# Linear attention, expert routing and two fused MLPs in one Trainium2 kernel: a new order of the first tiles and of the weight pieces, a gate of 12 products, a tally over 128 columns

## The chip, the cores and the metric

One core of one Trainium2 chip. The metric is the device time of one execution in microseconds (us). TensorE is called PE here, VectorE DVE, ScalarE ACT, GpSimd POOL, SyncE SP.

## The reference

Three layers follow one another on 4 batches x 8 heads x 768 positions x 64 features.

1. Linear attention with decay: for each head `state = gamma * state + k_t v_t^T`, `y_t = q_t state / 8`. The result, with the heads side by side, is x, 3072 tokens x 512.
2. A mixture of experts: `logits = x @ w_gate` (8 experts). All 24576 logits are taken in falling order; a token goes to an expert if the token is free and the expert holds fewer than 384. Each expert computes `relu(x w1) w2` on its 384 tokens (512 to 1024 to 512).
3. A second MLP on every token: `elu(x w_in) w_out` (512 to 2048 to 512).

## The kernel before, in words

**Attention, 24 tiles of 128 tokens, six to a batch.** For tile n PE computes `score(n)` (8 products q k, line 418), `attend(n)` (for a tile that does not open a batch, 4 products of the state with the decayed q, line 445, then 8 products of the masked scores with v, line 449), `add_state(n)` (8 products, line 430, not for the tile that closes a batch) and, two tiles behind, `gate(n-2)`. A float32 product is two instructions in the trace, so 8 products of line 418 show as x16. DVE masks the scores (`mask_scores`, line 902), POOL multiplies q and k by their decay (1296, 1308), ACT copies the state and x out of PSUM (714). The logits need nearly float32 accuracy, so x is split into three bf16 parts, high, middle and low, by ACT (`round_high`, `round_middle`) and DVE (`take_rest`, line 889, and `take_low`, line 895). `gate` multiplies high and middle by the first two parts of w_gate side by side (16 columns, line 469), high by the third (8 columns, 471), low by the first (8 columns, 474): 16 products, whose two halves of eight columns `keep_logits` adds with two DVE instructions (880, 881). In tiles 0 and 1 the order on PE is attend, add_state, score of the next tile; from tile 2 on it is score(n+1), gate(n-2), attend(n), add_state(n), so that score(2) and score(3) follow each other directly.

**Beside it** SP loads q, k, v two tiles ahead (four buffers each) and 16 pieces of w_in of 256 KB (`load_w_in`), one in the tiles n with n % 4 != 0 below 22, that is from tile 1 on; ACT and POOL split each into a high and a low part (`split_w_in`, 1313). Load, ACT copy and POOL subtraction belong to the same tile number by `feature_tile(n)`. DVE makes four tables of the q decay (`q_table`, 911) among the first tiles, and in iteration 6 a set of constants for the routing (1226 to 1231), among them `iota_first`, 768 columns.

**Routing.** The 384 best tokens of the next expert to fill are found digit by digit, eight rounds of four bits each. A round compares each token's rest with 16 digits (`masks`), counts per expert (`count`, line 525, or `count_wide`, 537), tells all partitions whether some expert is full (`spread`, 530, or `spread_wide`, 543) and subtracts the digit (`pick`, `pick_wide`). The first expert's rounds run alone, with the transposes of the remaining x tiles between them (459); the rounds of each later expert run inside the slot of the expert before. In a slot's round the counts stand as 128 rows (8 tiles x 16 digits) by 64 columns. `pred_wide` keeps the own columns (1009) and adds them to 8 per row (`tally`, 1012); `spread_wide` adds rows of the same digit with a 0/1 matrix (`same_digit`, 8 columns out); `pick_wide` takes the maximum, compares it, transposes 32x32, adds up and subtracts (1017 to 1021).

**Slots.** After the rounds of the first expert a gather brings its 384 rows; they are transposed (699) and split into high and low float32r parts by ACT (`evacuate_slot`, 842) and DVE (`split_slot`, 1193). A slot is 24 steps: `up` (hidden tile i of 128 features, 12 products, 590 to 592) and `down` (604 to 606, 614 to 616). Round d < 6 of the next expert sits at step d + 2: `count_wide`, `up`, `spread_wide`, `down`. After round 3 the low half of the key is merged in (`to_low_half`, 1027). The last two steps transpose the next expert's rows (571), three products for each quarter of the features, one quarter before and one after `up`. Each engine takes its instructions in the order of the program.

## Time and profile before

| | us |
|---|---|
| median of 3 runs | 999.72 |
| the runs | 999.72, 999.8, 995.4 |
| the profiled execution | 1001.43 |
| its span, first to last instruction | 999.6 |
| PE busy / DVE / ACT / POOL | 978.5 / 614.1 / 520.7 / 376.2 |

The span is 1.8 us shorter than the time of the same execution. Busy time of PE counts a product up to its modelled end, so the chain of waits and the stretches with gaps say more than the share.

### The profile page before, as it was taken

How to read it: one execution, taken by the hardware profiler on the slowest of the kernel's cores; microseconds unless marked ns; L12 is line 12 of the kernel's file. 1: busy time of each engine (PE TensorE's matmuls, PEld its weight loads, DVE VectorE, ACT ScalarE, POOL GpSimd, SP SyncE). 2: the span in 40 equal slices, each digit the busy share in tenths (PEclk: the TensorE clock that was granted, in tenths of full speed). 3: DMA queues.
4: the chain of work that ended last, by engine and by line, in shares of the span. 5: the costliest groups of instructions: out<-in, count | busy, mean ns of one | idle time of the engine just before them, and what ended most of it. 6: DMA issues, size and time to landing. Idle time of an engine off the chain costs nothing.

```text
span 999.6 us, 19133 instructions
## 1 busy us (share of the span) xinstructions
PE 978.5 (98%) x6710; PEld 881.6 (88%) x6710; DVE 614.1 (61%) x1542; ACT 520.7 (52%) x1065; POOL 376.2 (38%) x300
## 2 busy tenths in 40 slices
PE   7999989999999999999999999999999999999997
PEld 6899858989998899888998899899989998899996
DVE  4866766576567756675667656765576566742322
ACT  2667624456445553556355645564455536563653
POOL 3667112243423443243424342444234333434332
PEclk9999999999999999999999999999999999999998
DMA  8888458041004100230005000410041003200000
GB/s 319 311 288 310 153 177 295 1 169 32 31 0 164 35 30 1 81 119 0 31 1 198 0 31 0 168 31 31 0 168 31 31 0 113 86 0 32 1 1 31
DMA packets 33063, 87.65 MB, mean 88 GB/s; under 512 B 2944, under 2 KB 3968, under 8 KB 33024
## 3 DMA queue, kind: packets, MB, share of 16 engines
q1 hardware_dynamic: 29184, 74.54, 20.6%
q0 software_dynamic: 3840, 12.59, 3.9%
q8 instruction: 25, 0.41, 0.2%
q14 instruction: 14, 0.11, 0.0%
HBM read 74.53 MB, written 12.58 MB: 87 GB/s over the span
## 4 chain that ended last, share of the span: by engine, by line
PE 94%; DVE 3%; DMA 1%; issue 1%; ACT 0%; POOL 0%; POOLq 0%; SPq 0%; DVEq 0%
PE bank L590 14%; PE bank L592 13%; PE bank L591 13%; PE bank L616 9%; PE bank L615 9%; PE bank L614 9%; PE bank L604 5%; PE bank L606 5%; PE bank L605 4%; PE bank L449 2%; PE bank L418 2%; PE bank L445 2%; PE bank L459 1%; PE bank L571 1%; PE bank L430 1%
## 5 line engine op out<-in xcount | busy, mean ns | idle before, releaser
L590 PE MATMUL bank<-sb_yTh,sb_w_in_h 128*128 128x384 f32 x512 | 176.9, 346 | 0.0
L592 PE MATMUL bank<-sb_yTh,sb_w_in_l 128*128 128x384 f32 x512 | 172.3, 337 | 0.0
L591 PE MATMUL bank<-sb_yTl,sb_w_in_h 128*128 128x384 f32 x512 | 171.9, 336 | 0.0
L1347 POOL TENSOR_TENSOR sb_wb0l<-sb_w_out_raw,sb_wb0h 128x512 fp32r<-128x512 f32 x64 | 91.0, 1421 | 169.0 <-ACT sb_wb0h L714 169.0
L1347 POOL TENSOR_TENSOR sb_wb1l<-sb_w_out_raw,sb_wb1h 128x512 fp32r<-128x512 f32 x63 | 86.7, 1377 | 179.8 <-ACT sb_wb1h L714 179.7
L1127 DVE SCALAR_TENSOR_TENSOR bank<-bank,sb_h_pos 128x384 f32<-128x384 f32 x128 | 72.2, 564 | 85.4 <-ACT bank L809 82.3
L805 ACT ACTIVATE sb_h_neg<-bank 128x384 f32<-128x384 f32 x128 | 62.7, 489 | 78.1 <-PE bank L592 77.4
L590 PEld LDWEIGHTS bank<-sb_yTh,sb_w_in_h 128*128 128x128 f32 x512 | 96.4, 188 | 2.5
L591 PEld LDWEIGHTS bank<-sb_yTl,sb_w_in_h 128*128 128x128 f32 x512 | 96.3, 188 | 2.4
L592 PEld LDWEIGHTS bank<-sb_yTh,sb_w_in_l 128*128 128x128 f32 x512 | 96.1, 188 | 0.0
L1347 POOL TENSOR_TENSOR sb_wb1l<-sb_w_raw,sb_wb1h 128x512 fp32r<-128x512 f32 x32 | 41.4, 1294 | 91.8 <-ACT sb_wb1h L714 91.8
L1347 POOL TENSOR_TENSOR sb_wb0l<-sb_w_raw,sb_wb0h 128x512 fp32r<-128x512 f32 x32 | 41.3, 1291 | 80.2 <-ACT sb_wb0h L714 80.1
L809 ACT ACTIVATE bank<-sb_h_neg 128x384 f32<-128x384 f32 x128 | 63.5, 496 | 4.0
L806 ACT ACTIVATE sb_h_pos<-bank 128x384 f32<-128x384 f32 x128 | 62.6, 489 | 0.0
L714 ACT ACTIVATE sb_wb0h<-sb_w_out_raw 128x512 fp32r<-128x512 f32 x64 | 40.0, 625 | 13.1 <-PE bank L606 13.1
L1017 DVE TENSOR_REDUCE sb_most<-bank 128x1 f32<-128x8 f32 x56 | 9.2, 165 | 60.3 <-PE bank L543 60.3
L590 PE MATMUL bank<-sb_xTh,sb_wa0h 128*128 128x384 f32 x128 | 45.0, 352 | 0.3 <-DVE sb_xTl L1193 0.3
L590 PE MATMUL bank<-sb_xTh,sb_wa1h 128*128 128x384 f32 x128 | 44.9, 351 | 0.0
L592 PE MATMUL bank<-sb_xTh,sb_wa1l 128*128 128x384 f32 x128 | 43.1, 337 | 0.0
L591 PE MATMUL bank<-sb_xTl,sb_wa1h 128*128 128x384 f32 x128 | 43.0, 336 | 0.0
L592 PE MATMUL bank<-sb_xTh,sb_wa0l 128*128 128x384 f32 x128 | 43.0, 336 | 0.0
L591 PE MATMUL bank<-sb_xTl,sb_wa0h 128*128 128x384 f32 x128 | 42.9, 335 | 0.0
(279 smaller groups left out, 2607.6 us busy)
## 6 DMA issues: line engine op xcount, KB each, us to landing
sb_w_raw<-in_moe_w SPq DMA_DIRECT2D x14, 2048.0 KB, 10.5
sb_qk_in<-in_qk SPq DMA_DIRECT2D x24, 512.0 KB, 6.5
sb_kv_in<-in_kv SPq DMA_DIRECT2D x24, 512.0 KB, 5.4
sb_w_in_raw<-in_w_in SPq DMA_DIRECT2D x16, 256.0 KB, 5.5
sb_w_out_raw<-in_w_out SPq DMA_DIRECT2D x16, 256.0 KB, 10.0
x_rows<-sb_scores SPq DMA_DIRECT2D x12, 256.0 KB, 2.6
sb_w_raw<-in_moe_w SPq DMA_DIRECT2D x4, 512.0 KB, 3.9
sb_w_raw<-in_moe_w SPq DMA_DIRECT2D x2, 1024.0 KB, 8.7
```

What stands on the lines that cost most here:

```text
L590: mm(o, high[:, j, :], a[0][:, j, :], start=(j == 0), stop=False)
L591: mm(o, high[:, j, :], a[1][:, j, :], start=False, stop=False)
L592: last = mm(o, low[:, j, :], a[0][:, j, :], start=False, stop=(j == KT - 1))
L604: mm(o, wb[r][0][:, w], hid[i % 3][0][:, :], start=(i == 0), stop=False)
L614: mm(o, hid[i % 3][0][:, a], wb[r][0][:, :], start=(i == N1), stop=False)
L615: mm(o, hid[i % 3][0][:, a], wb[r][1][:, :], start=False, stop=False)
L616: last = mm(o, hid[i % 3][1][:, a], wb[r][0][:, :], start=False, stop=(i == STEPS - 1))
L805: nc.scalar.activation(h_neg[i % 2][:, :], h, ACT.Relu, scale=-1.0).then_inc(neg_ok, 1)
L806: nc.scalar.activation(h_pos[i % 2][:, :], h, ACT.Relu).then_inc(neg_ok, 1)
L809: nc.scalar.activation(h, h_neg[i % 2][:, :], ACT.Exp, scale=-1.0).then_inc(exp_ok, 1)
L1127: vec.scalar_tensor_tensor(out=h, in0=h, scalar=1.0, in1=h_pos[i % 2][:, :], op0=ALU.subtract, op1=ALU.add).then_inc(elu_ok, 1)
L1347: gp.tensor_tensor(wb[i % 2][1][:, :], raw, wb[i % 2][0][:, :].bitcast(F32), ALU.subtract).then_inc(wb_lo, 1)
```

## The change

Ten edits, in the order of the program: w_gate's three parts lie side by side and `gate` makes 12 products (high by 24 columns, middle by 16, low by 8), which one DVE reduction adds; `FEATURES` moves the w_in pieces to the tiles 4, 5, 7 to 11, 13 to 18, 20, 21 and 19, that is one in every tile from 4 to 21 but 6 and 12; the first q table is loaded ahead of tile 1's q and k; `attend` waits for its masks only behind the state products; PE computes a second warm-up product behind score(0), and up to tile 2 one score at a time; DVE makes the first two q tables before it masks tile 1; the routing constants are spread over the iterations 6 to 9; in the first expert's rounds a dummy product of 128 columns and one transpose move ahead of `spread`; the first `up` takes the high parts first; in the slots the two quarters are transposed together ahead of `up`, and tally and spread become 128 columns wide.

```diff
-SLOT_LINKS = 80
+SLOT_LINKS = 72
-        "same_digit": (s[:, None] % NT == s[None, :] % NT) * 1.0,
+        "digit_of": (s[:, None] % NT == np.arange(NT)[None, :]) * 1.0,
+    RAMP = 3
+    FEATURES = [n for n in range(4, TILES - 2) if n % CPB or n == 3 * CPB]
-        SUMS = slice(320, 320 + E)
+        SUMS = slice(320, 320 + E * NT)
+        TALLY = slice(448, 448 + E)
         def feature_tile(n):
-            return n - n // 4 - 1 if n % 4 and n < TILES - 2 else None
+            return FEATURES.index(n) if n in FEATURES else None
             load_kv(0)
+            sp.dma_start(tables[:, at - n_const:n_tables], consts[:, at:at + DM]).then_inc(q_table_ld, 16)
             load_qk(1)
-            sp.dma_start(tables[:, at - n_const:n_tables], consts[:, at:at + DM]).then_inc(q_table_ld, 16)
             def attend(n):
                 pe.wait_ge(kv_ld[n % LOADS], 16 * (n // LOADS + 1))
-                pe.wait_ge(masked, 2 * (n + 1))
...
                         mm(o[:, at], state[n % 2][:, j, :], q_dec[n % 2][:, at], start=(j == 0), stop=False,
                            skip_group_check=True)
+                pe.wait_ge(masked, 2 * (n + 1))
             def gate(n):
...
-                for part, have in ((high, xt_h), (middle, xt_m)):
+                for part, have, width in ((high, xt_h, 3 * E), (middle, xt_m, 2 * E), (low, xt_l, E)):
                     pe.wait_ge(have, n + 1)
                     for j in range(KT):
-                        mm(bank[6][:, 0:2 * E], part[:, j, :], w_gate_hm[:, j, :], start=(part is high and j == 0), stop=False)
-                for j in range(KT):
-                    mm(bank[6][:, 0:E], high[:, j, :], w_gate_l[:, j, :], start=False, stop=False)
-                pe.wait_ge(xt_l, n + 1)
-                for j in range(KT):
-                    last = mm(bank[6][:, 0:E], low[:, j, :], w_gate_hm[:, j, 0:E], start=False, stop=(j == KT - 1))
+                        last = mm(bank[6][:, 0:width], part[:, j, :], w_gate_parts[:, j, 0:width], ...)
             warm_up(1)
             score(0)
-            for n in range(2):
+            warm_up(1)
+            for n in range(RAMP):
+                if n == RAMP - 1:
+                    pe.wait_ge(gate_ok, 1)
+                    gate(n - 2)
                 attend(n)
                 add_state(n)
                 score(n + 1)
-            for n in range(2, TILES):
+            for n in range(RAMP, TILES):
                 if n < TILES - 1:
                     score(n + 1)
-                mm(bank[6][:, SUMS], same_digit[:, :], tally[:, :], start=True, stop=True).then_inc(bc_done, 1)
+                mm(bank[6][:, SUMS], ones_h[:, :], tally_e[:, :, :].rearrange("p e t -> p (e t)"),
+                   start=True, stop=True).then_inc(bc_done, 1)
+            def up_first():
+                pe.wait_ge(wa_lo, 1)
+                high, low = [part[:, :, :] for part in wa[0]]
+                o = hidden_bank(0)[:, 0:CAP]
+                for j in range(KT):
+                    pe.wait_ge(xT_hi, j + 1)
+                    mm(o, high[:, j, :], xT[0][:, j, :], start=(j == 0), stop=False)
+                    mm(o, low[:, j, :], xT[0][:, j, :], start=False, stop=False)
+                for j in range(KT):
+                    pe.wait_ge(xT_lo, j + 1)
+                    last = mm(o, high[:, j, :], xT[1][:, j, :], start=False, stop=(j == KT - 1))
+                last.then_inc(w1_done, 1)
                     if more and d >= 0:
                         transpose_slot(j + 1, j * (32 * TB) + 16 * TB, d)
+                        transpose_slot(j + 1, None, d + 1)
                     up(g + i, i, j)
-                    if more and d >= 0:
-                        transpose_slot(j + 1, None, d + 1)
                 count(n)
+                keep_clock(1, P)
+                transpose_x(8 + 2 * n, end=1)
                 spread(n)
-                transpose_x(8 + 2 * n)
+                transpose_x(8 + 2 * n, first=1)
                 transpose_x(9 + 2 * n)
-            up(0, 0, 0)
+            up_first()
             def keep_logits(n):
                 dve.wait_ge(lg_done, n + 1)
-                logits = bank[6][:, 0:2 * E]
-                link(vec.tensor_copy(lg_second[:, :], logits[:, E:2 * E]))
-                vec.scalar_tensor_tensor(out=lg[:, n, :], in0=logits[:, 0:E], scalar=0.0,
-                                         in1=lg_second[:, :], op0=ALU.add, op1=ALU.add).then_inc(lg_ev, 1)
+                vec.tensor_reduce(lg[:, n, :], bank[6][:, 0:3 * E].rearrange("p (z e) -> p e z", e=E), AX, ALU.add).then_inc(lg_ev, 1)
             def pred_wide(n):
...
-                    vec.tensor_reduce(tally[:, :], own[:, :, :].rearrange("p c e -> p e c"), AX, ALU.add).then_inc(full_ok, 1)
+                tally = bank[6][:, TALLY]
+                link(vec.tensor_reduce(tally, own[:, :, :].rearrange("p c e -> p e c"), AX, ALU.add))
+                vec.tensor_tensor(tally_e[:, :, :], tally.unsqueeze(2).broadcast_to([P, E, NT]),
+                                  const("digit_of").unsqueeze(1).broadcast_to([P, E, NT]),
+                                  ALU.mult).then_inc(full_ok, 1)
             def pick_wide(n, again=True):
...
-                link(vec.tensor_reduce(most[:, :], bank[6][:, SUMS], AX, ALU.max))
-                link(vec.tensor_scalar(half_ok[:, :], most[:, 0:1].broadcast_to([P, 32]), float(CAP), 0.5, ALU.is_ge, ALU.mult))
-                link(vec.transpose(half_oks[:, :], half_ok[:, :]))
-                link(vec.tensor_reduce(n_digit[:, :], half_oks[:, :], AX, ALU.add))
+                link(vec.tensor_reduce(most[:, :], bank[6][:, SUMS].rearrange("p (e t) -> p t e", e=E), AX, ALU.max))
+                link(vec.tensor_scalar(n_ok[:, :], most[:, :], float(CAP), None, ALU.is_ge, ALU.add, accum_out=n_digit[:, :]))
                 link(vec.tensor_scalar(rest[:, :], rest[:, :], n_digit[:, 0:1], 16.0, ALU.subtract, ALU.mult))
-            mask_scores(1)
             dve.wait_ge(q_table_ld, 16)
             q_table(1)
+            q_table(2)
+            mask_scores(1)
             take_rest(0)
             take_low(0)
-            q_table(2)
             mask_scores(2)
             for n in range(2, TILES):
                 take_rest(n - 1)
-                if n < TILES - 1:
+                if n >= RAMP and n < TILES - 1:
                     mask_scores(n + 1)
                 keep_logits(n - 2)
...
                 take_low(n - 1)
-                if n == 2:
+                if n < RAMP:
+                    mask_scores(n + 1)
                     q_table(3)
-                if n == 3:
+                if n == RAMP:
                     q_table(4)
                 if n == 6:
                     dve.wait_ge(c_ld, 16)
                     vec.memset(ones_b[:, :], 1.0)
-                    vec.tensor_copy(same_digit[:, :], const("same_digit"))
+                    vec.memset(ones_h[:, :], 1.0)
                     vec.memset(free[:, :], 1.0)
-                    vec.tensor_copy(iota_first, const("iota").unsqueeze(2).broadcast_to([P, P, TPG]))
+                if n in (7, 8):
+                    q = slice(P // 2 * (n - 7), P // 2 * (n - 6))
+                    vec.tensor_copy(iota_first[:, q, :], const("iota")[:, q].unsqueeze(2).broadcast_to([P, P // 2, TPG]))
+                if n == 9:
                     vec.tensor_copy(payload[:, :, 0:1].rearrange("p t o -> p (t o)"), const("token"))
                     link(vec.tensor_copy(lower_b[:, :], const("lower")))
```

## Rows read from the trace of the kernel before

**Rows 1.** Busy time by stretch, the slot from 264 us: PE, PEld, DVE, ACT, POOL, clock, DMA share, GB/s.

```profile
264.00:369.70 105.70, 105.69 (x601) 95.81 (x599) 68.87 (x171) 55.44 (x114) 39.09 (x30) 1.00 0.16 55
```

**Rows 2.** Chain that ended last, first 32 us: start, us, what.

```profile
2.30 6.89 DMA sb_kv_in<-in_kv
...
14.07 1.42 issue
15.49 2.04 PE bank L445 x8
...
20.29 2.69 PE bank L418 x32
...
27.70 1.00 PE bank L445 x8
```

**Rows 3.** The same chain over one tile of the middle stretch.

```profile
58.36 1.00 PE bank L445 x8
...
61.94 0.29 PE bank L469 x8
62.23 0.10 PE bank L471 x4
...
62.42 1.00 PE bank L445 x8
```

**Rows 4.** Timeline, 42 to 49 us, DVE and PE: start, us, engine, line, operation, [idle before].

```profile
42.56 1.61 DVE L1229 CAST sb_h_pos<-sb_consts 128x768 f16<-128x768 f32 x1
...
47.48 0.26 PE L469 MATMUL bank<-sb_w_gate_hm,sb_x_part0h 128*128 128x16 bf16 x4 [1.21 <-DVE sb_lg L881]
...
48.51 1.58 PE L445 MATMUL bank<-sb_q_dec,sb_state 128*128 128x128 f32 x8 [0.17 <-issue]
```

**Rows 5.** Busy time by stretch of 4 us, columns as in rows 1.

```profile
76.00:80.00 4.00, 4.00 (x76) 3.69 (x74) 2.72 (x6) 2.89 (x7) 3.44 (x4) 1.00 0.89 264
...
92.00:96.00 4.00, 4.00 (x74) 3.69 (x73) 2.72 (x6) 3.13 (x7) 3.79 (x4) 1.00 1.00 368
```

**Rows 6.** Timeline of a round of the first expert.

```profile
117.19 0.75 PE L525 MATMUL bank<-sb_mask,sb_stand 128*8 128x16 bf16 x24
...
118.20 0.18 PE L530 MATMUL bank<-sb_full,sb_ones_b 8*128 8x16 bf16 x1 [0.26 <-DVE sb_full L996]
118.31 1.09 PE L459 MATMUL bank<-sb_consts,sb_w_out_raw 128*128 128x128 f32 x8
...
118.91 0.70 DVE L983 TENSOR_TENSOR sb_mask<-sb_rest,sb_consts 128x128 bf16<-128x128 f32 x3
```

**Rows 7.** Timeline at the start of the first slot, ACT, DVE and PE.

```profile
150.15 1.64 ACT L714 ACTIVATE sb_xTh<-bank 128x384 fp32r<-128x384 f32 x4 [8.69 <-PE bank L699]
...
150.74 1.95 DVE L1193 TENSOR_TENSOR sb_xTl<-bank,sb_xTh 128x384 fp32r<-128x384 f32 x4 [3.56 <-ACT sb_xTh L714]
151.45 0.41 PE L590 MATMUL bank<-sb_xTh,sb_wa0h 128*128 128x384 f32 x1 [0.25 <-DVE sb_xTl L1193]
```

**Rows 8.** Timeline of rounds 3 and 4 in a slot, DVE.

```profile
279.40 0.56 DVE L983 TENSOR_TENSOR sb_mask<-sb_rest,sb_consts 128x384 bf16<-128x384 f32 x1
...
281.19 0.28 DVE L1012 TENSOR_REDUCE sb_tally<-sb_own 128x8 f16<-128x64 f32 x1
282.62 0.17 DVE L1017 TENSOR_REDUCE sb_most<-bank 128x1 f32<-128x8 f32 x1 [1.15 <-PE bank L543]
...
283.50 0.24 DVE L1021 TENSOR_SCALAR sb_rest<-sb_rest,sb_n_digit 128x24 f32<-128x24 f32 x1
```

**Rows 9.** The same timeline, PE where round 4 begins.

```profile
279.66 0.34 PE L606 MATMUL bank<-sb_hid0h,sb_wb1l 128*128 128x384 f32 x1
280.01 0.26 PE L537 MATMUL bank<-sb_stand,sb_mask 128*128 128x64 bf16 x3
```

**Rows 10.** Timeline of PE around three transposes in a slot.

```profile
243.68 0.49 PE L571 MATMUL bank<-sb_consts,sb_xg 128*128 128x128 f32 x3
243.93 0.42 PE L590 MATMUL bank<-sb_yTh,sb_w_in_h 128*128 128x384 f32 x1
```

More of the change, by code:

```diff
@@ L200, in build @@
         own = sb("own", [P, SET, E])
-        tally = sb("tally", [P, E], F16)
-        same_digit = sb("same_digit", [P, P], F16)
-        most = sb("most", [P, 1])
-        half_ok = sb("half_ok", [P, 32])
-        half_oks = sb("half_oks", [P, 32])
+        tally_e = sb("tally_e", [P, E, NT], F16)
+        ones_h = sb("ones_h", [P, P], F16)
+        most = sb("most", [P, NT])
         n_ok = sb("n_ok", [P, NT])
@@ L452, in attend, with transpose_x @@
                 last.then_inc(av_done, 1)
-            def transpose_x(n):
+            def transpose_x(n, first=0, end=KT):
                 pe.wait_ge(xt_sb, n + 1 if n < TILES - 1 else TILES + 1)
                 wait(pe, x_ev, n - 3)
-                for j in range(KT):
+                for j in range(first, end):
                     last = nc.tensor.transpose(bank[n % 4][:, P * j:P * j + P], x_T[n][:, P * j:P * j + P], const("ident"))
-                last.then_inc(tr_done, 1)
+                if end == KT:
+                    last.then_inc(tr_done, 1)
             def gate(n):
@@ L465, in gate @@
                 high, middle, low = x_parts[n % 2]
-                for part, have in ((high, xt_h), (middle, xt_m)):
+                for part, have, width in ((high, xt_h, 3 * E), (middle, xt_m, 2 * E), (low, xt_l, E)):
                     pe.wait_ge(have, n + 1)
                     for j in range(KT):
-                        mm(bank[6][:, 0:2 * E], part[:, j, :], w_gate_hm[:, j, :], start=(part is high and j == 0), stop=False)
-                for j in range(KT):
-                    mm(bank[6][:, 0:E], high[:, j, :], w_gate_l[:, j, :], start=False, stop=False)
-                pe.wait_ge(xt_l, n + 1)
-                for j in range(KT):
-                    last = mm(bank[6][:, 0:E], low[:, j, :], w_gate_hm[:, j, 0:E], start=False, stop=(j == KT - 1))
+                        last = mm(bank[6][:, 0:width], part[:, j, :], w_gate_parts[:, j, 0:width], start=(part is high and j == 0),
+                                  stop=(part is low and j == KT - 1), skip_group_check=True)
                 last.then_inc(lg_done, 1)
@@ L488, in warm_up, with keep_clock @@
                     mm(bank[4][:, :], state[0][:, 0, :], state[0][:, :, :].rearrange("p j d -> p (j d)"), start=True, stop=True)
-            def keep_clock(times):
+            def keep_clock(times, width=CLOCK):
                 for _ in range(times):
-                    mm(bank[4][:, 0:CLOCK], const("ident"), cst[:, 0:CLOCK], start=True, stop=True)
+                    mm(bank[4][:, 0:width], const("ident"), cst[:, 0:width], start=True, stop=True)
             pe.wait_ge(init_ok, 1)
@@ L1010, in pred_wide @@
                                        const("tile_of").unsqueeze(2).broadcast_to([P, SET, E]), ALU.mult))
-                with nc.allow_low_precision(reason="a tile's count is at most 128, exact in fp16"):
-                    vec.tensor_reduce(tally[:, :], own[:, :, :].rearrange("p c e -> p e c"), AX, ALU.add).then_inc(full_ok, 1)
+                tally = bank[6][:, TALLY]
[3 more added lines that the diff above has]
+                                  ALU.mult).then_inc(full_ok, 1)
             def pick_wide(n, again=True):
                 dve.wait_ge(bc_done, n + 1)
-                link(vec.tensor_reduce(most[:, :], bank[6][:, SUMS], AX, ALU.max))
-                link(vec.tensor_scalar(half_ok[:, :], most[:, 0:1].broadcast_to([P, 32]), float(CAP), 0.5, ALU.is_ge, ALU.mult))
-                link(vec.transpose(half_oks[:, :], half_ok[:, :]))
-                link(vec.tensor_reduce(n_digit[:, :], half_oks[:, :], AX, ALU.add))
+                link(vec.tensor_reduce(most[:, :], bank[6][:, SUMS].rearrange("p (e t) -> p t e", e=E), AX, ALU.max))
+                link(vec.tensor_scalar(n_ok[:, :], most[:, :], float(CAP), None, ALU.is_ge, ALU.add, accum_out=n_digit[:, :]))
                 link(vec.tensor_scalar(rest[:, :], rest[:, :], n_digit[:, 0:1], 16.0, ALU.subtract, ALU.mult))
@@ L1198, in _ @@
             dve.wait_ge(gate_ld, 16)
-            w_high, w_middle = w_gate_hm[:, :, 0:E], w_gate_hm[:, :, E:2 * E]
+            w_high, w_middle, w_low = [w_gate_parts[:, :, E * z:E * z + E] for z in range(3)]
             link(vec.tensor_copy(w_high, w_gate_sb[:, :, :]))
```

13 lines of the change are left out of this document (5 added, 8 removed).

## Prediction

> **What bounds the kernel now.** I read the busy time by stretch first. In a slot of 105.70 us PE is busy for 105.69 [rows 1], and there are eight slots, seven of which carry the next expert's rounds. So for 840 of 1000 us only what PE itself executes, or waits for, counts; DVE, ACT and POOL have room. The first 151 us are another matter, and there I read the chain of waits and, where it leaves PE, the timeline.
>
> At the start the chain runs over the load of tile 0's k and v, which lands at 9.19 [rows 2]. Then it is PE, but slow: the state products of tile 1 take 2.04 us, those of a later tile 1.00 [rows 2, 3]. The first is TensorE's lower level (1.2 GHz), the second the upper (2.4). The 32 score products from 20.29 take 2.69 [rows 2], so the clock rises within them, at about 21.4. Ahead of tile 1's state products PE waits 1.42 us [rows 2], for masks that these products don't use.
>
> From tile 3 on a tile's period is 4.06 us (58.36 to 62.42) without a gap [rows 3]. One place breaks it: in iteration 6 DVE does a cast of 1.61 us and more [rows 4]; the reduction of x is late, then the logits; PE stands 1.21 us, and afterwards its state products take 1.58 us instead of 1.00: it has fallen to the lower level. I date the loss by the starts of the state products: tile 7 at 42.56 in the timeline, tile 10 at 58.36, so 15.8 us for three periods that would take 12.18. Loss 3.6 us. The cast and the products of tile 7 start at the same 42.56 [rows 4].
>
> In a slot one stop stands out: before round 4 the masks end at 279.96, PE's last product of `down` began at 279.66 and the count follows 0.35 us behind it where such a product takes 0.17 to 0.18 of PE's time [rows 8, 9].
>
> **The change, part by part.** The sum is against the profiled execution, 1001.43 us (span 999.6 and 1.8 around it).
>
> *Ramp.* The masks are waited for behind the state products, so these begin at 14.07 instead of 15.49: -1.4 us. The masks end about 1.3 us after the score, the state products take 2.0, so the wait doesn't come back. Two q tables made first cost DVE some 1.7 us before 14.07, when it is idle. With that hole gone, PE works without a stop from 9.2 on. Before, the clock rose some 6 us behind the end of PE's last stop (15.49 to 21.4); the same distance from 9.2 gives about 15. Of the 6 us between, work that took 5.9 takes 2.95: -2.9. Against it: the parts of x of tile 0 must be done before gate(0), and DVE has five pieces of work to each of the tiles 2 and 3 (masks, rest, low, logits, a q table: near 4 us); I put 0.3 us for it. Together **-4.1**. Lower bound -1.4 (the hole alone; the clock rises as late as before). Upper bound -5.8: the second warm-up product fills the time to 8.4, the clock is up when tile 0 starts, and the 4.8 us up to 14.07 shrink as well, down to the landing of tile 1's q and k. The earlier q table lands 0.25 MB earlier and tile 1's q and k as much later (0.7 us, about 11.2); score(1) needs them at about 12, or at 10.7 with the fast clock. No piece of w_in stands in the queue until tile 4, so loads don't bind here.
>
> *Gate.* Four products without a row of their own take 0.10 us [rows 3]; 16 become 12: -0.10 a tile. PE sets the period in four tiles from 3 to 7, thirteen from 10 to 23, and gate(22) precedes transposes that PE does without a stop: 18 x 0.10 = **-1.8**. The wider products (24 columns) stay below the price of a weight load. One DVE instruction of two goes as well, about 0.2 us a tile, off the path.
>
> *Constants.* The 1.61 us cast becomes two of 0.8 us in two iterations, the rest moves to iteration 9. DVE stands idle about 1 us in each iteration (2.72 us busy of 4.00 [rows 5]), so the halves are covered; in iteration 9 perhaps 0.3 us shows. -3.6 + 0.3 = **-3.3**. Bounds: -3.6; -2.5, if one of the three delays still moves a gate by a microsecond.
>
> *Weight pieces.* From one in 3 of 4 tiles to one in 5 of 6, all from tile 4. In stretches that have such pieces ACT is busy for 2.89 to 3.13 us of 4.00 and POOL for 3.44 to 3.79 [rows 5]: both fit into 3.96, POOL narrowly, and it works more than a tile ahead of PE. Loads: a dense tile moves 2 x 0.524 + 0.262 = 1.31 MB in 3.96 us, 331 GB/s; full queues moved 368 [rows 5]. **0**, covered by that difference of a tenth; the price without it is a rival below.
>
> *Rounds of the first expert.* Eight transposes take the 0.9 to 1.0 us from spread to the next count, and PE waits about 0.35 between count and spread [rows 6]. The dummy is one float32 product of 128 columns, 0.25 us by the state products (1.00 for four), the transpose 0.11. Together 0.36: they fill the wait and may push spread by 0.1. A round is then bound by DVE's masks, whose first third ends at 119.2 while the count begins at 119.33: at most -0.1 in six rounds, +0.1 in the fourth and eighth, which DVE binds. **0** (-0.6 to +1.0).
>
> *First up.* It starts with the high part, ready at 150.65 instead of 151.3, and is bound by the low parts at the end (152.7) [rows 7]: end at 152.97 instead of 153.63, -0.65. The tally of the first round is then late by its extra instruction, 0.3, and was late before. **-0.4** (0 to -0.65).
>
> *Slots.* `pick_wide` from its first instruction to its last one's start takes 0.88 us [rows 8], with four instructions; now two, a reduction like 281.19's 0.28 and a comparison of 0.2: 0.5. The masks of round 4 come 0.4 earlier, the stop of 0.17 + 0.09 is covered: 7 x 0.26 = **-1.8**. The tally's third instruction, about 0.3 us, lies beside `up`: DVE has 1.15 us of idle before it is told of the spread [rows 8]. Three transposes of 128 columns take 0.25 up to the next start, and the product behind them 0.42 instead of 0.34 [rows 10]: such products are paced by the next weight load, which a short one leaves bare. So two triples together cost what they cost apart, and a spread of 128 columns what one of 8 does. **0** for both (up to +1.7, below).
>
> The page "TensorE: Matmul & The Clock Gate" of the Trainium skill (section Back-to-back issue gap) gives a product's spacing as its columns over 2.4 GHz and 2.5 ns, never below 25 ns: about 31 ns more for 128 columns than for 8, 56 times, 1.7 us. The transposes, also 128 columns wide, bear out that part of it hides.
>
> Sum: -4.1 - 1.8 - 3.3 - 0.4 - 1.8 = **-11.4**, or 990.0 against the profiled execution. That one lies 1.7 above the median; against the median 999.72 it is 988.3. I forecast **988.3**.
>
> **The rivals.**
> - *The clock rises as late as before.* For it: between 9.2 and 14.07 PE hardly stopped and the clock stayed low. Ramp -1.4 only: 991.0. Chance 0.15.
> - *The clock is up for tile 0.* The warm-up and score(0) leave PE no stop from 2.2 to 8.4; against: 0.8 us to 9.2 and waits for loads behind it. Ramp -5.8: 986.6. Chance 0.15.
> - *The wide spread costs its columns.* An increase of 30 ns on the path, 56 x 0.03 = 1.7 us: 990.0. Chance 0.15. The page named above says this.
> - *A DVE wait stays.* The casts, or the q tables in tiles 2 and 3, still move gates, and the clock falls once more: 3.6 and 1 us of the gains don't come: 992.9. For it: POOL and DVE slowed each other at 42.56. Chance 0.1.
> - *The weight pieces bind (slower).* Place: the 16 tiles with a piece. If the loads fall to 264 GB/s, the lowest rate of a stretch [rows 5], 1.31 MB take 4.97 us instead of 3.96: 16 x 1.0 eat the gain and more: 1004. It decides below 331 GB/s. Against it: the 264 came at a share of 0.89, with fewer pieces asked for. Chance 0.03.
> - *The ramp doesn't do what it says*, because loads bind it: 368 GB/s [rows 5] bring a tile's 1.05 MB in 2.85 us, less than PE's work on it at either level: I give it no chance of its own.
>
> **How the numbers follow.** Forecast 0.42, rivals 0.58 as above. Likeliest bounds: 985.5 (ramp and rounds at their best) to 991. The range that holds 8 in 10 takes in both clock cases and most of the late DVE: 985.0 to 993.0. About 0.5% is what a measurement here tells from none; the three runs of before already span 4.4 us, which a clock that rises or falls at another moment would explain. Faster by over 0.5% means below 994.7: 0.93. Within: 0.05. Slower: 0.02.
>
> **What would show it.** The chain: no `issue` of 1.42 before tile 1's state products, and these or the masked products of tile 1 near 1.0 us for the first time, tile 3 starting near 23.5 instead of 27.70; a period of 3.96; no PE wait around 47 and a granted clock of 1.00 there; the slot at 105.4 instead of 105.7; the product behind spread_wide as long as before. I am wrong if tile 3 starts after 26, if PE waits for x parts or ACT waits for w_in pieces from tile 7 on, or if the slot grows.

## The result and the profile after

The changed kernel takes 989.99 us (median of 6 runs, 987.83 to 991.33) against 999.76 for the kernel before (6 runs, 995.27 to 1000.76). The ratio is 0.9917, with a 95% interval of 0.9892 to 0.9942: 9.8 us faster, where 11.4 were forecast (988.3). Measured again beside experiment 10, the same two kernels gave 990.72 and 994.87, only 4.2 us apart (ratio 0.9943, 0.9924 to 0.9963; the two intervals overlap), so all that is known of the gain is that it lies between about half a per cent and one per cent. The profiled execution took 991.33 us, its span 989.5, which is 10.1 below the profiled execution of before. All differences by stage below are between these two. Both lie high among their kind: 991.33 is the highest of six, and 1001.43 lies above all but one of the 51 other runs of the kernel before (994.07 to 1003.48).

I cut both spans at the same events and took the differences. Stages end where the masked products of tile 3, 7, 10 and 22 start, at the first count, where the first expert's rounds are over (first instruction of `finish_a1`), at the copy of its gathered rows, at `up` of hidden tile 1, at the first wide spread, at the first wide spread of the seventh slot, and at the end.

```
stage, us                   before    after   change  forecast
start to tile 3              28.63    22.01    -6.6    -4.1
tile 3 to 7                  15.00    14.55    -0.45   -0.4  gate
tile 7 to 10                 15.66    11.89    -3.8    -3.3  constants
tile 10 to 22                45.90    45.43    -0.5    -1.2  gate
tile 22 to first count        9.79    11.96    +2.2    -0.2  gate
rounds of the first expert   16.92    18.00    +1.1     0
to the copy of its rows      18.25    17.70    -0.55    0
to up(1), first wide spread   8.01     7.84    -0.2    -0.4
slots                       841.47   840.13    -1.3    -1.8
```

The sum is near the forecast because misses cancel, and that is luck: the ramp gave 2.5 us more, and the end of the tiles and the rounds took back 3.3 that I had put at nothing. The forecast counts the gate's 0.10 in 18 tiles; the three tiles from 7 to 10 have it as well, 0.3 us that my sum left out.

The chain of waits of after, first 27 us (start, us, what):

```profile
3.24 7.17 DMA sb_qk_in<-in_qk
...
10.48 1.45 POOL sb_q_dec L1325
...
12.07 1.13 PE bank L444 x8
13.20 1.02 PE bank L449 x16
...
18.71 1.99 PE bank L418 x32
20.69 0.39 PE bank L470 x12
21.08 1.00 PE bank L444 x8
```

The `issue` of 1.42 and the state products of 2.04 [rows 2] are gone. Tile 1's state products take 1.13: the clock is at its upper level. They start at 12.07, bound by the load of tile 1's q and k and POOL's product behind it, so DMA is on the chain where masks were. The gate takes 0.39, where it was 0.48 (61.94 to 62.42 [rows 3]); the next tile's state products start at 25.05 in this chain, 3.97 behind these.

The timeline of PE in after at the start (start, us, engine, line, operation, [idle before]):

```profile
2.17 2.08 PE L485 MATMUL bank<-sb_state 128*128 128x512 f32 x2 [2.17 <-DVE sb_zeros L888]
4.37 2.06 PE L418 MATMUL bank<-sb_qk_in 64*128 64x128 f32 x16
6.36 1.13 PE L485 MATMUL bank<-sb_state 128*128 128x512 f32 x2
8.51 1.09 PE L449 MATMUL bank<-sb_scores,sb_kv_in 128*64 128x128 f32 x16 [1.02 <-DMA sb_kv_in<-in_kv]
```

The same warm-up product takes 2.08 at 2.17 and 1.13 at 6.36, so the clock rose about where the second one starts. It stayed up over the stop of 1.02, and tile 0's 16 masked products took 1.09 instead of about 2. This is the rival "clock up for tile 0", which I gave 0.15.

The chain at the end of the tiles, after:

```profile
91.91 0.56 DVE sb_pick L930
...
92.49 1.29 DVE sb_pick L931
...
94.15 0.71 DVE bank L901
...
96.75 0.39 ACT sb_state L729
...
97.39 1.13 PE bank L444 x8
98.52 1.91 PE bank L449 x16
100.42 1.05 PE bank L459 x4
...
108.16 0.71 PE bank L524 x24
108.87 0.42 PE bank L490 x2
109.29 0.11 PE bank L459
```

Here lies the 2.2. DVE, then ACT, then a late state product, and then 16 masked products of 1.91 instead of 1.02: PE stopped and its clock fell. Busy time by stretch of after shows the level (us, busy PE, PEld, DVE, ACT, POOL, granted clock, DMA share, GB/s):

```profile
98.40:101.80 3.40, 3.40 (x26) 3.02 (x24) 1.75 (x8) 1.55 (x4) 0.00 (x0) 0.51 0.00 0
```

The last rows of the chain are a round: the dummy (L490) takes 0.42 of PE's time and the transpose 0.11. From count to spread it is now 1.21 us (108.12 to 109.33 in the timeline) where it was 1.01 [rows 6]; from spread to the next count 1.05 instead of 1.13. The round is 2.27 instead of 2.14 in five of seven intervals.

In the slots, the timeline of DVE in round 2 (of the first slot), after:

```profile
166.75 0.29 DVE L1025 TENSOR_TENSOR sb_tally_e<-bank,sb_consts 128x128 f16<-128x128 f32 x1
168.12 0.29 DVE L1032 TENSOR_REDUCE sb_most<-bank 128x16 f32<-128x128 f32 x1 [1.07 <-PE bank L542]
168.44 0.17 DVE L1033 TENSOR_SCALAR_CACHE_REDUCE sb_n_ok<-sb_most 128x16 f32<-128x16 f32 x1
...
168.66 0.24 DVE L1034 TENSOR_SCALAR sb_rest<-sb_rest,sb_n_digit 128x24 f32<-128x24 f32 x1
```

The third tally instruction lies in idle time, and `pick_wide` takes 0.54 up to its last start instead of 0.88 [rows 8]. Both were as forecast.

### The profile page after: what moved, and what is told of

The parts are those of the page before. It is cut to its first block, busy times and chain, and to the rows that moved or that the text cites. A ratio compares the mean times of both kernels' runs of the same rounds, so it can differ in the third digit from the quotient of the medians.

```text
span 989.5 us, 18922 instructions
## 1 busy us (share of the span) xinstructions
PE 973.2 (98%) x6636; PEld 876.6 (89%) x6636; DVE 609.3 (62%) x1520; ACT 520.2 (53%) x1065; POOL 375.3 (38%) x300
## 4 chain that ended last, share of the span: by engine, by line
PE 95%; DVE 2%; DMA 1%; ACT 1%; issue 0%; POOL 0%; SPq 0%; POOLq 0%; DVEq 0%
PE bank L590 14%; PE bank L592 13%; PE bank L591 13%; PE bank L629 9%; PE bank L630 9%; PE bank L628 9%; PE bank L618 5%; PE bank L620 5%; PE bank L619 5%; PE bank L449 2%; PE bank L418 2%; PE bank L444 2%; PE bank L490 1%; PE bank L459 1%; PE bank L571 1%; DMA sb_qk_in<-in_qk 1%
## 5 line engine op out<-in xcount | busy, mean ns | idle before, releaser
L1032 DVE TENSOR_REDUCE sb_most<-bank 128x16 f32<-128x128 f32 x56 | 16.2, 290 | 56.5 <-PE bank L542 56.5
L729 ACT ACTIVATE sb_wb0h<-sb_w_raw 128x512 fp32r<-128x512 f32 x32 | 20.3, 634 | 41.2 <-PE bank L620 33.7
```

The lines of the kernel that those rows point to most:

```text
L729: return nc.scalar.activation(o, i, ACT.Copy)
```

## The experiments

The theory after reading the two traces: the early clock makes the ramp; the pieces away from tile 1 are a condition of it; the pieces in the late tiles cost time behind tile 18 and at the end; the dummy and transpose cost 1.1 us in the rounds. Edits are against the changed kernel. Medians are given where a kernel was timed more than once, and stages come from one trace each. How far one trace can be trusted is seen from experiment 10, the changed kernel once more: tile 0 to 3 took 13.81 us (after: 13.50), tile 10 to 22 46.56 (45.44), tile 22 to the first count 10.55 (11.96), the slots the same within 0.15. The kernel before had a median of 996.76 (19 runs) beside the first four kernels, 996.98 (11) beside the next four and 994.87 (15) beside the last three; only a ratio, or a comparison within such a group, is safe.

**1. The old places of the pieces.**

```diff
-    FEATURES = [n for n in range(4, TILES - 2) if n % CPB or n == 3 * CPB]
+    FEATURES = [n for n in range(1, TILES - 2) if n % 4]
```

> The changed kernel with the w_in pieces back in the tiles n % 4 != 0 below 22, all else as changed. Theory A (the pieces in tiles 18, 20 and 21 cost the end of the attention stage: POOL's third instruction shifts its multiplication of q onto DVE's products of two SBUF tiles, DVE waits for it, PE stands 1.3 us in all, the clock falls): from the masked products of tile 22 to the first count 9.7 to 10.3 us instead of 12.0, DVE's instruction of line 931 near 0.33 us instead of 1.28, and tile 19 starts 4.0 us behind tile 18 instead of 4.6. Rival B (the lateness at the end comes from DVE's own work there and from the clock's moment, not from the pieces): still 11.5 to 12.5 us. For the ramp: if the early pieces were what slowed it before, tile 3 starts 0.5 to 2 us later than at 22.0; if not, at 22.0. Whole: A 988 or less, B 990.

Measured: 992.23 us (990.29 to 996.76, 11 runs), ratio 0.9947 (0.9929 to 0.9965). From tile 0 to tile 3: 16.77 us instead of 13.50, so 3.3 lost; from tile 22 to the first count 9.78 instead of 11.96, so the whole 2.2 regained, with line 931 of DVE at 0.33 us as the theory had it. The forecast for the whole (988 or less) and for the ramp (0.5 to 2 us) missed. The chain of waits in the ramp:

```profile
10.65 10.32 DMA sb_w_in_raw<-in_w_in
...
20.99 0.02 ACT sb_w_in_h L729
...
22.38 0.39 ACT sb_state L729
...
23.01 2.05 PE bank L444 x8
```

A piece that no product of the ramp needs lands 10.3 us after its issue; the DMA share from 10.6 to 21.0 is 1.02 at 410 GB/s, so the queues are full, mostly with q, k and v. ACT takes its instructions in order and waits 2.94 us for it in the timeline; the copy of the state stands behind that, PE stops for 2.2 and its clock falls at 22.5 (products of 2.05 again) and stays low for 6.8 us: tile 3 to 7 takes 16.58 instead of 14.55, so the loss goes on behind tile 3. The prediction said of the pieces only that none stands in the queue before tile 4. It did not see that this can be what keeps the early clock: without that edit 3.3 us of the ramp were lost in this execution. It is the highest of the eleven, 4.5 us above their median, with a mean granted clock of 0.992 where the ten others have 0.994 to 0.998. So the fall is not shown for the usual run; by the medians (ratio 0.9947, against 0.9943 for the changed kernel in 10) the old places cost elsewhere about what they give back at the end.

**2. The rounds as before.**

```diff
                 count(n)
-                keep_clock(1, P)
-                transpose_x(8 + 2 * n, end=1)
                 spread(n)
-                transpose_x(8 + 2 * n, first=1)
+                transpose_x(8 + 2 * n)
```

> The changed kernel with the first expert's rounds as before: no dummy, all transposes behind spread. Theory A (dummy and transpose take 0.42 us where PE waits 0.35, and spread is issued about 0.12 later): the time from the first count to the last round's end falls from 17.9 to 16.9 us and a round from 2.26 to 2.14. Rival B (the rounds are longer for another reason, as the later transposes' buffers or ACT's copies): 17.9 stays. If the dummy is what keeps the clock at its upper level, it falls in the rounds and they grow beyond 18.5. Whole: A 989.0, B 990.

Measured: 988.78 us (987.18 to 988.99, 4 runs), ratio 0.992 (0.989 to 0.9949). The rounds take 16.91 us, as before the change: the edit costs 1.1. The stage from tile 22 to the first count took 10.54: PE stopped as in after, but the clock did not fall. Theory A held: the rounds and a round (2.14) are as it said, and no run has a mean granted clock below 0.996.

**3. The dummy out, the transpose left ahead of the spread.**

```diff
-                keep_clock(1, P)
```

> The changed kernel without the dummy product, with one transpose still ahead of spread. Theory A (only what exceeds the wait of 0.35 us costs; one transpose takes 0.11 and fits): spread is issued no later than before, a round takes 2.05 to 2.10 us, bound by DVE's first masks, and the eight take 16.3 to 16.6. Rival B (the queue of PE costs a fixed time whenever a wait stands behind other work): rounds of 2.14 or more.

Measured: 990.85 us (one run), and the rounds took 18.93, more than with the dummy. The stretches show why:

```profile
105.70:114.60 8.90, 8.65 (x135) 6.64 (x135) 5.46 (x30) 4.57 (x9) 0.00 (x0) 1.00 0.87 320
114.60:123.80 9.20, 9.20 (x103) 7.34 (x103) 4.26 (x24) 3.58 (x6) 0.00 (x0) 0.50 0.51 189
```

In the middle of the rounds the granted clock fell to 0.50 and stayed there. This was not expected. The price of the transpose alone is read from the rounds before the fall, by the starts of their counts:

```profile
107.04 0.75 PE L524 MATMUL bank<-sb_mask,sb_stand 128*8 128x16 bf16 x24
109.10 0.75 PE L524 MATMUL bank<-sb_mask,sb_stand 128*8 128x16 bf16 x24
```

They are 2.06 us apart, where the kernel before and kernel 2 have 2.14: the transpose fits into PE's wait, as theory A said, and saves 0.08 a round; the count's weight load then waits 0.20 for DVE's masks. So what makes the changed kernel's rounds longer is the dummy, 0.21 a round beside the transpose. The run also gives a reason for the dummy: without it PE stands ahead of every spread (0.3 us at most in kernel 8, in all eight rounds; here the spread's weight load waits 0.19), and in some executions the clock falls in these rounds.

**4. One warm-up product.**

```diff
             warm_up(1)
             score(0)
-            warm_up(1)
```

> The changed kernel without the second warm-up product. Theory A (the second warm-up is what brings the upper clock level ahead of tile 0): the first masked products take about 2.0 us instead of 1.1, the granted clock rises near 15, tile 3 starts at 23.5 to 24.5 instead of 22.0, whole 991.5 to 992.5. Rival B (the order of the scores and the masks' place do it all): tile 3 at 22.0, whole 990.

Measured: 991.82 us (990.83 to 993.87, 10 runs), ratio 0.9946 (0.9925 to 0.9968). PE's timeline has tile 0 at the lower level:

```profile
7.83 1.98 PE L449 MATMUL bank<-sb_scores,sb_kv_in 128*64 128x128 f32 x16 [1.54 <-DMA sb_kv_in<-in_kv]
```

Its chain has tile 1's masked products at 1.09 (from 13.21), so the clock rises between the two. From tile 0 to tile 3 it took 14.26 instead of 13.50: the second warm-up gives 0.8 us. Even without it the clock is up by 13.2, where the kernel before had it at about 21.4, so the early clock does not hang on this product. Theory A was right on tile 0's products and on the whole time (991.5 to 992.5). It had the clock rise near 15 and tile 3 start at 23.5 to 24.5, and tile 3 started at 22.09.

**5. Tally and spread as before the change** (8 columns, `same_digit`, four instructions in `pick_wide`).

```diff
-                mm(bank[6][:, SUMS], ones_h[:, :], tally_e[:, :, :].rearrange("p e t -> p (e t)"),
-                   start=True, stop=True).then_inc(bc_done, 1)
+                mm(bank[6][:, SUMS], same_digit[:, :], tally[:, :], start=True, stop=True).then_inc(bc_done, 1)
...
```

> The changed kernel with the rounds in the slots as before: tally of 8 columns, the 0/1 matrix of equal digits, maximum, comparison, 32x32 transpose, sum. Theory A (the shorter pick takes the stop ahead of round 4 away, and the wide product costs PE nothing because the next weight load paces it): from the first to the last slot's first spread 634.2 us as before instead of 633.1, a round without the stop 4.53 against 4.51, with it 4.60 to 4.78; the first spread comes 0.3 earlier behind up(1), 4.5 instead of 4.9. Rival B (the gain in the slots comes from the paired transposes): 633.1 stays.

Measured: 993.82 us (one run). Slots: 634.01 and 207.24, against 633.08 and 207.06 in after and 634.22 and 207.25 before. So theory A held: 1.1 of the 1.3 us come from this part, and the 0.2 that are left fall, by elimination, to the one other edit in the slots, the order of the transposes. `up(1)` to the first spread is 4.53 again instead of 4.88: the third tally instruction costs 0.35 in the one place where nothing covers it. The rest of the time above after's lies in tiles 7, 13 and 19, each about 1.1 us longer than in after. The `same_digit` copy in iteration 6 can account for the first at most; the other two stay unexplained.

**6. The routing constants all in iteration 6.**

```diff
-                if n in (7, 8):
-                    q = slice(P // 2 * (n - 7), P // 2 * (n - 6))
-                    vec.tensor_copy(iota_first[:, q, :], const("iota")[:, q].unsqueeze(2).broadcast_to([P, P // 2, TPG]))
-                if n == 9:
+                    vec.tensor_copy(iota_first, const("iota").unsqueeze(2).broadcast_to([P, P, TPG]))
```

> The changed kernel with the routing constants made in iteration 6 again in one piece. Theory A (this cast, drawn out by POOL's instructions, makes PE stand 1.2 us and the clock fall): tiles 7 to 10 take 14.5 to 15.6 us instead of 11.9, with a wait of PE for the logits or x parts near 1 us and a stretch at the lower clock level. Rival B (with the clock up early and one DVE instruction less for the logits the cast is covered): 11.9 to 12.9 and no fall of the clock.

Measured: 989.58 us (one run). Tile 3 to 7 takes 14.80 instead of 14.55 and tile 7 to 10 12.52 instead of 11.89: 0.9 us, not 3.3. The rival's numbers came. The longest stop in PE's timeline there:

```profile
39.74 0.26 PE L470 MATMUL bank<-sb_w_gate_parts,sb_x_part0l 128*128 128x8 bf16 x4 [0.24 <-DVE sb_x_part0l L907]
39.96 1.13 PE L444 MATMUL bank<-sb_q_dec,sb_state 128*128 128x128 f32 x8
```

The stop is 0.24, not 1.21 [rows 4], and the clock stays up.

**7. The same number of pieces, each loaded one to three tiles earlier and split one tile after the load.** Loads in tiles 2 to 5, 7 to 11, 13 to 18 and 20; ACT splits the piece of tile n-1, POOL that of n-3.

```diff
-    FEATURES = [n for n in range(4, TILES - 2) if n % CPB or n == 3 * CPB]
+    FEATURES = [2, 3, 4, 5, 7, 8, 9, 10, 11, 13, 14, 15, 16, 17, 18, 20]
...
-                if feature_tile(n) is not None:
-                    split_w_in(feature_tile(n))
+                if n and feature_tile(n - 1) is not None:
+                    split_w_in(feature_tile(n - 1))
...
```

> The changed kernel with ACT and POOL taking each w_in piece one tile later behind the same load, and the pieces in the tiles 2 to 5, 7 to 11, 13 to 18 and 20. Theory A (ACT waits for the landing of a piece and holds up the state copy behind it, which costs tiles 13 and 19 0.15 to 1.2 us in the four runs so far; at the end POOL's multiplication of q holds DVE's products of two SBUF tiles): tiles 13 and 19 start 4.12 us behind the tile before, no PE wait for ACT's state copy above 0.1, tiles 10 to 18 take 28.95, from tile 22 to the first count 9.8 to 10.3 us; the ramp up to tile 3 stays within 0.5 of 13.5. Rival B (the loads themselves bind, later use only moves the wait): the same waits appear one tile later or at the loads of q and k.

Measured: 987.96 us (one run). The ramp is unchanged (13.50), tiles 12 to 13 and 18 to 19 are 4.12 each, and tile 22 to the first count is 9.79 as in the kernel before. PE's waits for ACT's state copy shrink from 0.8 us in two places to 0.3 in one (0.1 at most was expected). The edit does two things at once, the earlier load and the later split, and no run takes them apart. It also leaves POOL without a piece in its iteration 22, just ahead of tile 23's q product; kernel 1 has none there either. The chain at the end of the tiles:

```profile
91.84 0.34 DVE sb_pick L931
...
95.16 0.39 ACT sb_state L729
...
95.79 1.13 PE bank L444 x8
96.92 1.02 PE bank L449 x16
97.95 0.59 PE bank L459 x4
```

**8. Pieces as in 7 and rounds as in 2.**

> The kernel of the run before this one, with the first expert's rounds without dummy and with all transposes behind spread. If both theories hold the two gains add: 989.5 - 1.1 for the rounds - 2 for the pieces, 986 to 987.5, and clearly below 995 in every run; if the loads bind or the clock falls in the rounds without the dummy, 989 or more.

Measured: 987.26 us (985.92 to 990.22, 6 runs), ratio 0.9904 (0.988 to 0.9927). The lowest median of all, as expected, but its interval overlaps those of kernels 2 and 9, and the spread is wide. Its profiled execution (990.22) shows the reason in the chain:

```profile
108.53 1.02 PE bank L459 x8
...
110.68 1.90 PE bank L459 x8
```

From 110.5 to 123.3 the granted clock was 0.51, and the rounds took 20.35 us instead of 16.9.

**9. Pieces as in 7, the dummy kept, all eight transposes behind the spread.**

```diff
                 keep_clock(1, P)
-                transpose_x(8 + 2 * n, end=1)
                 spread(n)
-                transpose_x(8 + 2 * n, first=1)
+                transpose_x(8 + 2 * n)
```

> The kernel with the pieces used one tile later, and in the first expert's rounds the dummy product ahead of spread, but all transposes behind it. Theory A (dummy and transpose together exceed PE's wait of 0.35 us, the dummy alone, 0.22, fits; it is what keeps the clock up): the rounds take 16.9 to 17.0 us as without any, no run has a mean granted clock of 0.992 or less, the whole lies 1.1 us below the one with dummy and transpose, 986.5 to 987.0 in the median with a spread below 3 us. Rival B (the dummy alone already delays spread, or the clock needs the transpose too): rounds of 17.5 or more, or a fall of the clock inside them in the profile or in one of the runs.

Measured: 988.29 us (988.18 to 989.71, 6 runs), ratio 0.9923 (0.99 to 0.9945). A round is 2.24, count to spread 1.11, and the eight rounds take 17.61: 0.7 above kernel 2, which is the dummy; the transpose beside it makes the other 0.4 of the edit's 1.1 us. Without the dummy the transpose costs nothing (3). On the time rival B was right (rounds of 17.5 or more), and the median lies above theory A's 986.5 to 987.0; on the clock theory A was right: no run has a mean of 0.992 or less.

**10. The changed kernel again, on the same chip as 9.**

> The changed kernel itself, as a measure beside the run before on the same chip. Theory A: 989 to 991 in the median, 2 to 4 us above the kernel with later pieces and the dummy alone. Rival B (the differences seen so far are the chips' and the clock's): the two within 1 us.

Measured: 990.72 us (988.89 to 993.99, 10 runs), ratio 0.9943 (0.9924 to 0.9963). So kernel 9 beats the changed kernel by 2.4 us, and its runs spread over 1.5 us instead of 5.1. In the two traces ACT waits for w_in pieces in three places of this kernel, 1.7 us in all, and in none of kernel 9.

**11. The masks waited for ahead of the state products.**

```diff
                 pe.wait_ge(kv_ld[n % LOADS], 16 * (n // LOADS + 1))
+                pe.wait_ge(masked, 2 * (n + 1))
...
-                pe.wait_ge(masked, 2 * (n + 1))
                 for h in range(H):
```

> The changed kernel with attend waiting for its masks ahead of the state products again. Theory A (in the ramp PE waits for DVE's masks, the state products fill that time): tiles 0 to 3 take 1 to 3 us more than 13.5, with PE waits for the masks of tiles 1 and 2 of about 1 us each; from tile 3 on nothing changes. Rival B (behind the loads and the q decay of tile 1 the masks are ready anyway): 13.5 to 14.

Measured: 994.25 us (one run). Tile 0 to tile 3 takes 15.81 instead of 13.50: 2.3 us, as theory A said. PE's waits, 8 to 30 us:

```profile
PE bank L445 <- DVE sb_scores L914: 1.4, 1, 1.4
PE bank L445 <- issue: 1.0, 1, 1.0
```

One hole at tile 1 as before the change, and a second at tile 2. The clock stayed up over both.

## Why the prediction was right or wrong

**The end result** came out in the forecast's direction and close to its size, 1.7 us above the 988.3. Step by step it was less good.

**Ramp: the mechanism was right, the moment was wrong.** I forecast -4.1, by moving the rise of the clock as far behind the end of PE's last stop as before (about 15 us). It rose at about 6.4, within the second warm-up product. The measured -6.6 contains 0.7 by which tile 0's k and v landed earlier (8.5 instead of 9.2; the landing lay between 7.7 and 8.5 in the twelve traces from the change on, and there is one trace of before, so whether the change has a part in it stays open). The other 5.9 is my upper bound of 5.8, which was priced for this case. Its parts, each taken out alone and read from one trace: masks behind the state products 2.3 (11), no piece before tile 4 3.3 (1, in its highest run), second warm-up 0.8 (4). They sum to 6.4 since they share the clock. The step that failed is the date of the rise, which I carried over from the kernel before (about 15, measured 6.4). "Loads don't bind here" held, by the pieces' new places, but I gave these places no price. The "against" that I had named for the rival, a stop of 0.8 up to 9.2, did not count: PE stood for 1.02 and the clock stayed.

**Gate: right.** 0.10 a tile, a period of 3.96 to 3.97 wherever nothing else is late.

**Constants: the size was right, the cause only in part.** The stage gained 3.5 beside the gate. But with all casts back in iteration 6 only 0.9 is lost (6). In the kernel before a stretch from 49.0 to 52.4 ran at a clock of 0.50 with PE busy throughout, work of 1.7 us at the upper level; that loss followed a stop of 1.21, and with the other edits the stop is 0.24:

```profile
49.00:52.40 3.40, 3.40 (x34) 3.18 (x34) 2.70 (x6) 1.48 (x3) 3.19 (x4) 0.50 0.33 130
```

What made the stop short isn't separated: the chain on DVE in iteration 6 is 2.7 us in kernel 6 (34.44 to 37.1) against 3.45 in the kernel before, since `same_digit` is no cast any more and logits take one instruction, and the clock and the loads stood differently too. So I had put the whole of a loss on its first link. It is also open how often the kernel before had this loss. Its one trace has a mean clock of 0.994 and stretches of 3.4 us at 0.50 from 49.0 and from 141.2, which by an estimate from their length take 0.0034 off the mean; 17 of its 45 runs beside the experiments have 0.997 or 0.998. In those the clock likely fell at neither place.

**Weight pieces: wrong, +2.7 against kernel 7** (2.4 between the traces of 10 and 9). The term that failed is the 0 for the pieces, and my own sign for it came: ACT waits for a piece behind tile 7. I compared totals (rates of queues, busy shares of ACT and POOL) and found room. There was room; the cost came through order. In tile 19, and in tile 13 of other traces, ACT waits for the landing of the piece that it splits in the same tile:

```profile
78.92 0.63 ACT L729 ACTIVATE sb_w_in_h<-sb_w_in_raw 128x512 fp32r<-128x512 f32 x1 [0.36 <-DMA sb_w_in_raw<-in_w_in]
...
79.93 0.75 ACT L729 ACTIVATE sb_state<-bank 64x256 f32<-64x256 f32 x2
...
80.94 1.13 PE L444 MATMUL bank<-sb_q_dec,sb_state 128*128 128x128 f32 x8 [0.50 <-ACT sb_state L729]
```

From tile 10 to 22 that is 0.5 us against kernel 7, and 0.3 to 1.9 in the other traces with these places (2.8 in kernel 5). At the end of the tiles the cost is 2.2, and its first link is DVE beside POOL (timeline of after, both engines):

```profile
91.00 1.27 POOL L1330 TENSOR_TENSOR sb_w_in_l<-sb_w_in_raw,sb_w_in_h 128x512 fp32r<-128x512 f32 x1 [0.47 <-ACT sb_w_in_h L729]
91.91 0.55 DVE L930 TENSOR_TENSOR sb_pick<-sb_lg,sb_best 128x160 f32<-128x160 f32 x1
92.23 1.35 POOL L1325 TENSOR_TENSOR sb_q_dec<-sb_qk_in,sb_tables 128x512 f32<-128x512 f32 x1
92.49 1.28 DVE L931 TENSOR_TENSOR sb_pick<-sb_pick,sb_consts 128x160 f32<-128x160 f32 x1
```

With a piece for POOL in front, POOL's q product runs from 92.23 to 93.58, and DVE's small product of two SBUF tiles ends at 93.77, 0.19 after it; the one before it ended at 92.46, 0.19 after POOL's subtraction. In kernel 7 the q product starts 1.0 earlier against tile 22's masked products, and L931 takes 0.34. Relative to tile 22, DVE is then 0.75 earlier, and so is tile 23's state product. The other 1.4 are the clock, which fell behind these stops in after and in the kernels 4 and 11, and did not in five others with the same places (10.5 us for the stage, not 12), kernel 10 among them, which is the changed kernel itself. So 0.75 of the 2.2 came in all eight traces with these places, the rest in three.

The page "SBUF — State Buffer" of the Trainium skill (section SBUF: two separate sides) says that DVE and GpSimd share a pair of ports which one instruction holds as a whole, and that a DVE instruction with two inputs in SBUF needs it against a GpSimd instruction that reads SBUF. The rows agree: both DVE products end 0.19 us behind POOL's instruction.

**Rounds: wrong, +1.1, the upper bound.** The mis-sized term is the dummy. I priced it at 0.25 us, a fourth of the state products; alone between products of other forms it takes 0.42 (L490 in the chain). With the transpose that is 0.53 in place of a wait of about 0.35. And "bound by DVE's masks" didn't decide: the round became longer by what PE does between count and spread, 0.20, less the 0.08 that the transpose leaves on the other side, so by 0.12 to 0.13, and the fourth by 0.20. Without the dummy a round was 2.06 (3), so the masks did bind there: the forecast of at most -0.1 a round fits the transpose alone.

**First up and slots: right in kind, too large.** The first `up` ends 0.5 earlier (I said 0.65), the first spread then comes 0.35 later in relation to it. In the slots I took one stop, 0.25 ahead of round 4 [rows 9], for all seven. The others are 0.07 to 0.09 in the trace of before: I had read the one slot where it is large. It is partly made up by 0.014 a round that I had not forecast. Seven slots gain 0.19 each; a slot without the long stop takes 105.45 us, where it took 105.63.

**Wide spread: right at nothing.** The wide product is followed after 0.04 us by a product of 0.42, as the narrow one of the kernel before was (the last two lines):

```profile
167.85 0.23 PE L542 MATMUL bank<-sb_tally_e,sb_ones_h 128*128 128x128 f16 x1
167.89 0.42 PE L618 MATMUL bank<-sb_hid1h,sb_wb0h 128*128 128x384 f32 x1
...
282.39 0.18 PE L543 MATMUL bank<-sb_tally,sb_same_digit 128*128 128x8 f16 x1
282.43 0.42 PE L604 MATMUL bank<-sb_hid1h,sb_wb0h 128*128 128x384 f32 x1
```

The rival's 1.7 us did not come. The page "TensorE: Matmul & The Clock Gate" of the Trainium skill (section Back-to-back issue gap) has the spacing of an isolated product grow with its columns. For this product, ahead of a float32 product's weight load, the rows show no growth, and the measurement decides.

**Open.** Why the stage up to the copy of the rows is 0.55 shorter: it lay between 16.4 and 19.1 in the twelve traces, shortest in kernel 6, where the clock did not fall in it, as it did in the others. Why two kernels with the same DVE work (5 and after) differ by 2.2 us in the tiles 13 and 19, and why after and kernel 10, the same program, differ by 1.1 us from tile 10 to 22. And what decides in which execution the clock falls in the rounds.

## What to carry to other kernels

Room in totals does not make a load free. Ask which in-order engine waits for it, and what stands behind that wait: with splits one tile after loads from tile 2 on no cost was left here, with splits in the tile of their load it was up to 3.3 us in one stage of one trace. Read a stop in every slot before multiplying it. And when a small product goes between two others, price it by a row where it stands alone, not by its share of a row of many. And look where the profiled execution lies among the runs before pricing a loss by its trace.

## What the hardware showed that I had not expected

The clock in the rounds of the first expert depends on the execution. In 56 runs without a dummy there (the kernel before, 45 runs beside the experiments, and kernels 2, 3 and 8) the mean granted clock was 0.992 or less in 15, and two traces show the place: over 12 us at 0.50 from the middle of the rounds on (3 and 8). In 47 runs with a dummy it was that low once, and that trace shows the fall at 22.5 us (1). So a product of 0.42 us a round costs 0.7 us in every run, and the fall that it seems to keep away cost 2 and 3.4 in the two traces. That the low means without a trace have the same cause is likely, not shown: 13 of the 15 are the kernel before, whose clock falls in other places too. The median without the dummy is 987.26 (8), with it 988.29 (9), on different chips and with intervals that overlap, so which is better isn't shown; the spread of six runs is 1.5 us with it against 4.3.

A cast of 384 columns on DVE took 0.97 and 0.92 us in after, and in kernel 1 1.12 and 0.35. The first of these ended 0.22 us behind POOL's subtraction (43.10 to 44.37), at the second POOL was idle (46.72 to 47.98). Both lines are kernel 1's:

```profile
43.47 1.12 DVE L1245 CAST sb_h_pos<-sb_consts 128x384 f16<-128x384 f32 x1
...
47.37 0.35 DVE L1245 CAST sb_h_pos<-sb_consts 128x384 f16<-128x384 f32 x1
```

Twice 0.35 is 0.7 us, so by this estimate more than half of the 1.61 us cast of the kernel before [rows 4] was a wait for POOL, which was at work from 41.25 to 45.07 there, and halving the cast would not halve that.
